# Softmax reciprocals laid along the rows by two transfers through DRAM instead of six transposes a pair

### What does this kernel compute?

```python
def _attn_ref(q, k, v, proj):
    ...
    mask = q_bucket[:, :, :, None] == k_bucket[:, :, None, :]
    scores = scale * np.matmul(q, k.transpose(0, 1, 3, 2))
    scores = np.where(mask, scores, -1000000000.0)
    scores = scores - np.max(scores, axis=-1, keepdims=True)
    attn = np.exp(scores)
    attn = attn / (np.sum(attn, axis=-1, keepdims=True) + 1e-09)
    return np.matmul(attn, v).astype(np.float32)
```

### What was edited?

For pairs 0 to 6 SyncE stores the 128 x 12 reciprocals in a DRAM scratch with the rows in order, waits for the store, and reads them back with two transfers, each of which repeats one head's 768 values on 64 partitions of `rwide`. VectorE multiplies by `rwide` directly. The product of the first half moves from tile 1 to tile 3 of the next pair's first head, behind that tile's maxima; that of the second half keeps its tile, ahead of the tile's low parts as before. The last pair keeps the spreading on GpSimd and the transposes.

```diff
+            def send_inverse(i):
+                wait(inv_ok, i + 1)
+                sp.dma_start(rows[i].rearrange("t s p -> p (t s)"), rinv[:].rearrange("p t s -> p (t s)"),
+                             allow_slow_non_contiguous=True).then_inc(row_st, 16)
+                sp.wait_ge(row_st, 16 * i + 16)
+                if not opening(i):
+                    sp.wait_ge(r_ok, inverse_read(i - 1, 1))
+                for s in range(2):
+                    sp.dma_start(rwide[D * s:D * s + D, :, :], rows[i, :, s, :].partition_broadcast(D)).then_inc(row_ld, 16)
...
                 spread_head(i + 1, 1)
                 spread_code(1)
+                send_inverse(i)
                 if not opening(i) and not (i >= WRES):
                     load_w(0, i, i)
...
-                    if t == s and not opening(i):
-                        spread_inverse(i - 1, s)
...
             def guard_sums(i):
                 if not opening(i):
-                    act.wait_ge(wide_ok, i)
+                    act.wait_ge(row_st, 16 * i)
...
             def normalise(i, c, bank=None):
                 if bank is None:
-                    bank = turn[bank_of[inverse_use(i, c)]]
-                dve.wait_ge(bc_mm, 2 * i + c + 1)
+                    dve.wait_ge(row_ld, 32 * i + 32)
+                    by = rwide[:].rearrange("p t q -> p (t q)")[:, half_cols[c]]
+                else:
+                    dve.wait_ge(bc_mm, c + 1)
+                    by = bank[:, 0:HALF]
...
-                    if t == s + 1 and not opening(i):
-                        normalise(i - 1, s)
+                    if t == 2 and s == 1 and not opening(i):
+                        normalise(i - 1, 1)
                     if t != AWAY:
                         low_probs(i, s, t)
+                    if t == 3 and s == 0 and not opening(i):
+                        normalise(i - 1, 0)
...
                     if t == 5 and s == 1:
-                        widen_inverse(i)
+                        if i == PAIRS - 1:
+                            widen_inverse(i)
```

More of the change, by code:

```diff
@@ L75, in constant_table, with build @@
     return t
-def build(nc, q, k, v, proj, w_in1, w_out1, w_in2, w_out2, coef_a, coef_b, table, out):
+def build(nc, q, k, v, proj, w_in1, w_out1, w_in2, w_out2, coef_a, coef_b, table, rows, out):
     w_in = [w.rearrange("(k p) f -> p k f", p=P) for w in (w_in1, w_in2)]
@@ L181, in build @@
         add_ok, inv_ok, wide_ok = sem("add_ok"), sem("inv_ok"), sem("wide_ok")
+        row_st, row_ld = sem("row_st"), sem("row_ld")
         t_ok = sem("t_ok")
@@ L291, in turns @@
                             take(tile_use(i, s, t, o), (0, 1) if last(i, s) and t >= EARLY[0] else (0, 1, 2))
-                        if t == s and i:
-                            take(inverse_use(i - 1, s))
                         if s == 0 and t in (2, 4) and i < PAIRS - 1:
@@ L502, in bit_sums, with spread_inverse @@
                     x.then_inc(bit_mm, 1)
-            def spread_inverse(i, c, bank=None):
-                if bank is None:
-                    bank = turn[bank_of[inverse_use(i, c)]]
-                    bank_read(inverse_use(i, c))
+            def spread_inverse(c, bank):
                 if c == 0:
-                    pe.wait_ge(wide_ok, i + 1)
+                    pe.wait_ge(wide_ok, 1)
                 for m in range(OT):
@@ L628, in head_tail @@
                 for c in range(2):
-                    spread_inverse(PAIRS - 1, c, ps_t[:, c, :])
+                    spread_inverse(c, ps_t[:, c, :])
             def hidden(layer, c, f):
@@ L965, in normalise @@
                 if bank is None:
-                    bank = turn[bank_of[inverse_use(i, c)]]
-                dve.wait_ge(bc_mm, 2 * i + c + 1)
+                    dve.wait_ge(row_ld, 32 * i + 32)
[3 more added lines that the diff above has]
+                    by = bank[:, 0:HALF]
                 dve.wait_ge(xf_ok, 2 * (2 * i + 1) + c + 1)
                 dve.wait_ge(xl_ok, 2 * i + c + 1)
-                tt(y_a[:, 2 + c, :], x_f[:, c, :], bank[:, 0:HALF], ALU.mult).then_inc(r_ok, 1)
+                tt(y_a[:, 2 + c, :], x_f[:, c, :], by, ALU.mult).then_inc(r_ok, 1)
             def prologue():
@@ L1128, in widen_inverse @@
             def widen_inverse(i):
-                done = held(2 * i)
                 wait(inv_ok, i + 1)
-                if not opening(i):
-                    pool.wait_ge(bc_mm, done)
+                pool.wait_ge(r_ok, inverse_read(i - 1, 1))
                 ts(rwide[:].rearrange("p t (s d) -> p (t s) d", s=2),
@@ L1269 @@
     out = nc.dram_tensor("out_dram", (B * S, DM), F32, kind="ExternalOutput").ap()
-    build(nc, *args, out)
+    rows = nc.dram_tensor("rows_dram", (PAIRS, QT, 2, P), F32).ap()
+    build(nc, *args, rows, out)
     result = run_bass_kernel_spmd(nc, [arrays], core_ids=[0])
```

### What did one profiled run look like?

How to read it: one execution, slowest core, us unless ns; L and a number is a source line. 1 busy time by engine, 2 the same in 40 slices (tenths; PEclk the granted TensorE clock), 3 DMA queues, 4 the chain that set the end, 5 groups by cost and what they waited for, 6 DMA issues and landing times.

```text
span 757.2 us, 11596 instructions
## 1 busy us (share of the span) xinstructions
PE 748.4 (99%) x3787; PEld 643.7 (85%) x3787; DVE 669.2 (88%) x753; ACT 586.3 (77%) x1067; POOL 606.5 (80%) x511
## 2 busy tenths in 40 slices
PE   8999999999999999999999999999999999999998
PEld 5999999998998788888888888888788888888886
DVE  6899898998977999999987989989999899859984
ACT  7899989988985777776655767788878887758874
POOL 6688899889745999889775899879988787648874
DMA  7754754755600233000000012211200100010001
GB/s 197 194 130 118 198 156 116 203 137 125 173 2 1 76 91 99 14 1 1 1 0 1 1 56 84 75 41 57 80 1 1 56 0 1 1 55 2 1 0 56
DMA packets 35323, 49.31 MB, mean 65 GB/s; under 512 B 3736, under 2 KB 20376, under 8 KB 35264
## 3 DMA queue, kind: packets, MB, share of 16 engines
q1 hardware_dynamic: 35264, 48.57, 24.0%
HBM read 26.42 MB, written 3.15 MB: 39 GB/s over the span
## 4 chain that ended last, share of the span: by engine, by line
PE 61%; POOL 4%; DVE 2%; issue 1%; ACT 1%; POOLq 0%
PE bank L655 10%; PE bank L657 10%; PE bank L656 10%; PE bank L682 6%; PE bank L684 6%; PE bank L683 6%; PE bank L691 5%; PE bank L690 5%; PE bank L692 5%; DVE bank L1055 1%; POOL g_lo L1217 1%; POOL t_e L1209 1%; POOL t_g L1200 1%; POOL t_u L1195 1%; POOL t_g L1212 0%
## 5 line engine op out<-in xcount | busy, mean ns | idle before, releaser
L1217 POOL TENSOR_TENSOR g_lo<-t_g,g_hi 128x512 fp32r<-128x512 f32 x96 | 125.3, 1305 | 62.3 <-ACT g_hi L858 62.3
L1044 DVE RECIPROCAL bank<-t_d 128x512 f32<-128x512 f32 x48 | 160.9, 3352 | 12.6 <-ACT t_d L832 12.4
L1055 DVE RECIPROCAL bank<-t_e 128x512 f32<-128x512 f32 x48 | 160.9, 3351 | 1.5 <-POOL t_e L1209 1.5
L942 DVE TENSOR_SCALAR_CACHE_REDUCE prob<-ps_s 128x768 f32<-128x768 f32 x96 | 90.8, 948 | 5.3 <-PE ps_s L526 2.5
L655 PE MATMUL bank<-x_hi,w_b 128*128 128x512 f32 x240 | 93.5, 390 | 0.4 <-DVE t_g L1052 0.4
L657 PE MATMUL bank<-x_hi,w_b 128*128 128x512 f32 x240 | 93.4, 389 | 0.0
L656 PE MATMUL bank<-x_lo,w_b 128*128 128x512 f32 x240 | 93.4, 389 | 0.0
L722 ACT ACTIVATE prob<-prob,nmax 128x768 f32<-128x768 f32 x96 | 89.8, 936 | 1.7 <-DVE prob L942 1.1
L832 ACT ACTIVATE t_d<-t_u,cst 128x512 f32<-128x512 f32 x48 | 34.8, 725 | 60.2 <-POOL t_u L1195 38.6
L858 ACT ACTIVATE g_hi<-t_g 128x512 fp32r<-128x512 f32 x96 | 60.0, 625 | 27.7 <-DVE t_g L1058 25.8
L1195 POOL TENSOR_TENSOR t_u<-t_u,t_e 128x512 f32<-128x512 f32 x48 | 63.1, 1314 | 16.0 <-ACT t_u L819 15.2
(11 more groups left out here) (168 smaller groups left out, 2157.6 us busy)
## 6 DMA issues: line engine op xcount, KB each, us to landing
w_raw<-moe_w_in_dram SPq DMA_DIRECT2D x32, 256.0 KB, 2.7
w_raw<-moe_w_out_dram SPq DMA_DIRECT2D x32, 256.0 KB, 2.7
q_raw<-q_dram SPq DMA_DIRECT2D x8, 384.0 KB, 4.6
k_raw<-k_dram SPq DMA_DIRECT2D x8, 384.0 KB, 5.1
v_raw<-v_dram SPq DMA_DIRECT2D x8, 384.0 KB, 3.4
qa<-q_hi SPq DMA_DIRECT2D x16, 192.0 KB, 2.9
out_dram<-w_raw SPq DMA_DIRECT2D x12, 256.0 KB, 2.1
qb<-q_hi SPq DMA_DIRECT2D x15, 192.0 KB, 2.6
```

Of the source, the lines that this page charges most:

```text
L942: nc.vector.tensor_scalar(prob[:, t % 3, :].rearrange("p (o k) -> p o k", o=2), ps_s[:, t % 2, :, 0:HALF], MASKED, FAR, ALU.min, ALU.min, ...
L1044: nc.vector.reciprocal(inverse[:, :], t_d[:]).then_inc(rc_ok, 1)
L1055: nc.vector.reciprocal(inverse[:, :], t_e[:, j, :]).then_inc(rc_ok, 1)
L1217: tt(g_lo[:, f % 4, :], t_g[:, f % 2, :], g_hi[:, f % 4, :].bitcast(F32), ALU.subtract).then_inc(gl_ok, 1)
```

### What were the times without the change?

| What | Value |
|---|---|
| time, median of 3 | 759.18 us (758.95 to 759.4) |
| profiled execution, own time | 758.97 us |
| its span in the trace | 757.2 us |
| busy in the span: TensorE, VectorE, GpSimd, ScalarE | 99%, 88%, 80%, 77% |
| granted TensorE clock | 1.00 of full speed |
| attention, about | the first 235 us |
| `row_max` on VectorE (L942), mean | 948 ns |
| `low_probs` on VectorE (L953), mean | 549 ns |
| `widen_inverse` on GpSimd (L1133), 8 times | 837 ns median |
| transposes of the reciprocals (L512) | 48, 272 ns each as modelled |

### Faster or slower?

New time over old: 1.0692, so slower.

The kernel after the change takes 811.72 us (median; 810.71 to 813.9) against 759.29 us before: a ratio of 1.0692, with a 95% interval of 1.068 to 1.0705. That is 52.4 us slower. The profiled execution took 813.9 us, its span is 811.9 us. One execution of one later kernel (793.2 us, the product moved three tiles on) was in a slower state of the chip and is left out of that kernel's time.

What follows compares the result with a forecast made beforehand. TensorE was taken to bound the attention; removed transposes gain 4 to 7 us in all, and factors arriving between 100.7 and 102.7 likeliest keep about 4 us of it: 755.0 us, range 753.0 to 768.0.

Steps and rivals of the forecast that it cites:

- the bound: In a 35 us stretch of the attention, TensorE is busy all 35.00 us, VectorE, ScalarE and GpSimd about 32.
- the removed transposes: Seven of eight pairs lose two groups of three transposes on TensorE: 0.6 to 1.0 us a pair, 4 to 7 in all.
- GpSimd's spreading: GpSimd loses seven spreads of 0.84 us, said to be not on the path.
- The slack of 0.9 us: At the moved product, behind the maximum ending at about 101.6: factors arriving up to about 102.5 cost nothing.
- the store's landing: SyncE's store of 1,536 four-byte pieces: 20 to 40 ns each, 96 on each engine, 4 to 6 us to landing.
- the loads: Two broadcast loads after the store on SyncE's queue: about 3.2 us with their issues.
- The other side: Pieces cost 80 ns or more, VectorE holds TensorE some 3 us a pair: about 775 us; chance of slower 0.34.

### Why was the prediction wrong?

The prediction was 755.0 us, faster by 4; measured were 811.72 us, slower by 52. The main cause: the store of the 1,536 reciprocals, four bytes each and side by side in DRAM, completes only 9.3 to 10.9 us after its issue, in each of seven pairs. With the same bytes stored as 128 pieces of 48 the loads left after 2.2 us and the kernel took 754.65 us; so the late completion accounts for 57 us, and the rest of the change for a gain of 5. With the 1,536 pieces kept, but written 64 bytes apart, the kernel took 757.4 us in a single execution.

**Right: the bound and the removed transposes.** The prediction held that TensorE sets the pace of the attention, and that taking six transposes out of a pair is worth 4 to 7 us in all. With the store made prompt, the kernel took 754.65 against 759.68 us, 5.0 us less, and TensorE was busy again for 34.63 of 35 us. That is the net of the whole change; the transposes alone were not measured. GpSimd's spreading, which fell away too, was off the path: TensorE had waited for it 0.3 us in all. The slack of 0.9 us that the prediction gave the moved product was about right too: in one pair after the change VectorE stood 7.9 us at the product and TensorE 6.7 us behind it.

**Wrong: the store's landing.** This is the step that failed. "I estimate 20 to 40 ns for four bytes, 96 on each engine, so 4 to 6 us to landing": a price for each packet was worked out from larger packets and multiplied by their number. The packets were cheaper than that: all 1,536 went through 16 engines in 1.1 us, 11 ns each. The other 7 us lay behind them, in the completion. From the store's issue to the product it took 15.9 us in one pair, where the prediction had 7.2 to 9.2. No row of before had a small store to DRAM that something waited for, and the only stores there, of 256 KB, land in 2.1 us. What sets the 7 us is how the pieces lie: the same 1,536 pieces written 64 bytes apart landed in 3.6 us. Why neighbours complete late stays open.

**Too short: the loads.** The prediction gave the two loads 3.2 us with their issues. From the first issue to the product they took 6.5 us in one pair after the change (118.92 to 125.46), and 6.4 in a pair of the kernel with the 48-byte pieces. There the store took only 2.2 us, so that the two together, 8.6 us, were within what the prediction had allowed for them; the product waited 0.58 us in that pair and 1.0 us in all, which cost nothing to speak of. That this kernel's 754.65 us lies so near the predicted 755.0 is in part luck: its store was shorter, and its loads longer, than the prediction's sum had them.

**The other side was named, but with the wrong price.** The prediction's way to a slower kernel was that the pieces cost 80 ns or more and the factors come 3 us a pair too late: 775 us. The mechanism was the right one, the chain from the store to the product to TensorE. Its cause was not a price for each piece, and its size was 7.6 us of waiting a pair on VectorE, 53.4 in all, of which some 45 us reached TensorE.

**Left out: the clock.** In one pair, after a wait of 6.7 us, TensorE worked for about 3 us at a granted clock of 0.50. The stretch of work behind the wait took 3.55 us where it had taken 2.04, some 10 us if all seven pairs are alike. By this estimate the sum nearly closes: about 45 us idle and 10 us at the low clock, less 5 for the rest of the change, is 50 of the 52.4 us.

**Left out: the queue.** SyncE waits for the store in the middle of its program, and the next pair's copies, its queries, keys and values and the weights stand behind it. The prediction looked at the store only as a step towards the product. With the loads issued ahead of the store, so that the product had its factors in time but SyncE was held as before, the kernel still took 778.23 us, and GpSimd waited 36.8 us for the values, in place of 13.7 before. With the store and loads as in the change and the product three tiles later, the product waited 1.1 us in all and the kernel took 782.64 us. So the slow store is paid for at the product first, and more slack there leaves 24 to 28 us over a prompt store. The waits put them down to the held queue; no run freed the queue alone.

### What carries over to other kernels?

Here a store that is read back cost its completion, not its packets: look for a store of the same shape and layout in a trace before a round trip through DRAM is put on the way of a bound engine, and where there is none, measure it alone. Four-byte pieces that lie side by side are the ones to distrust; the same bytes in runs of 48, or the same pieces spread out, completed in a fifth to a little over a third of the time. And where one queue issues everything in order, a wait in it delays all that is behind it: count that as a second path, because more slack on the first does not remove it.

### What did the runs show of the hardware that was not expected?

- 1,536 four-byte writes to DRAM passed the DMA engines in 1.1 us in both layouts; the completion came 9.3 to 10.9 us after the issue where they lay side by side, and 3.6 us after it where they lay 64 bytes apart. With 128 pieces of 48 bytes it was 2.1 us.
- In one pair TensorE's granted clock fell to 0.50 (1.2 GHz) within an idle stretch of 6.7 us and stayed there for some 3 us after work had come back.
- The product that reads its factors from on-chip memory in place of PSUM took 0.56 us in each pair after the change, against 0.55 from PSUM before. With the first half's product moved three tiles later the median of all 14 was 1.1 us, among them the second halves that had not moved, and with the pieces 64 bytes apart one took 2.2 us. It may be what runs beside it; no run isolates that.
